# First layer of two mixtures of experts in products of 64 weight columns, with 64 columns moved for an expert's short last tile

## What was changed

Each product of the first layer is made in two, for weight columns 0 to 63 and 64 to 127 of the block, which write the lower and the upper half of the partitions of the same accumulator. The table gets, for each expert, the number of blocks of 64 rows. Its upper bits are the number of whole tiles, its lowest bit tells whether a short tile (at most 64 rows) follows; that one has a second copy of the tile's body, in which the first layer moves 64 columns in place of 128.

```diff
+                link(vec.scalar_tensor_tensor(out=tabs[phase][:, T_N, 2 * E:3 * E], in0=pad_[:, 0:E], scalar=float(BLK - 1),
+                                              in1=begun[:, :], op0=ALU.add, op1=ALU.subtract))
+                link(vec.tensor_scalar(tabs[phase][:, T_N, 2 * E:3 * E], tabs[phase][:, T_N, 2 * E:3 * E], 6, None, ALU.arith_shift_right))
-                link(vec.scalar_tensor_tensor(out=tabs[phase][:, T_N, E:2 * E], in0=tabs[phase][:, T_CUM, 0:E], scalar=32.0,
-                                              in1=tabs[phase][:, T_N, 0:E], op0=ALU.mult, op1=ALU.add))
+                link(vec.scalar_tensor_tensor(out=tabs[phase][:, T_N, E:2 * E], in0=tabs[phase][:, T_CUM, 0:E], scalar=64.0,
+                                              in1=tabs[phase][:, T_N, 2 * E:3 * E], op0=ALU.mult, op1=ALU.add))
...
-                def hidden(js, slot):
+                def hidden(js, slot, n=P):
                     for j in js:
                         for c in range(DC):
-                            last = mm(hTp[j // 4][:, j % 4, :], w1s[slot][:, c, j * P:(j + 1) * P], xT[:, c, :],
-                                      start=(c == 0), stop=(c == DC - 1))
+                            for a in (0, P // 2):
+                                last = mm(hTp[j // 4][a:a + P // 2, j % 4, 0:n], w1s[slot][:, c, j * P + a:j * P + a + P // 2],
+                                          xT[:, c, 0:n], start=(c == 0), stop=(c == DC - 1))
...
-                        both = pe.value_load(tabs[phase][0:1, T_N, ds(eo * WSLOT + (E + slot), 1)], min_val=32, max_val=32 * 31 + 31)
-                        n_e = both & 31
-                        with pe.If(n_e > 0):
-
+                        both = pe.value_load(tabs[phase][0:1, T_N, ds(eo * WSLOT + (E + slot), 1)],
+                                             min_val=FIRSTS * 64, max_val=31 * 64 + 63)
+                        n_whole, n_half = (both & 63) >> 1, both & 1
+
+                        def weights_in(slot):
                             pe.wait_ge(w1_loaded[slot], eo * LOAD + (FIRSTLOAD + 2 * LOAD * phase))
                             carry()
                             pe.wait_ge(w2_loaded[slot], eo * LOAD + (FIRSTLOAD + 2 * LOAD * phase))
                             carry()
-                            with pe.Fori(0, n_e) as te:
-                                t = pe.snap(te + (both >> 5))
+
+                        with pe.If(n_whole > 0):
+                            weights_in(slot)
+                            with pe.Fori(0, n_whole) as te:
+                                t = pe.snap(te + (both >> 6))
                                 pe.sem_inc(p.weights_here, 1)
                                 tile(t, slot)
+                        with pe.If(n_half > 0):
+                            weights_in(slot)
+                            t = pe.snap((both >> 6) + n_whole)
+                            pe.sem_inc(p.weights_here, 1)
+                            tile(t, slot, n=BLK)
```

More of the change, by code:

```diff
@@ L1590, in weights_of, with tile @@
                     pe.sem_inc(p.weights_here, 1)
-                def tile(t, slot, late=False):
+                def tile(t, slot, late=False, n=P):
                     pe.wait_ge(p.x_copied, t + 1)
-                    hidden(range(0, 4), slot)
+                    hidden(range(0, 4), slot, n)
                     if phase == 0:
                         transpose_y(t)
-                        hidden(range(4, 6), slot)
+                        hidden(range(4, 6), slot, n)
                         chunk_logits(t)
-                        hidden(range(6, 7), slot)
+                        hidden(range(6, 7), slot, n)
                         add_logits(t)
-                        hidden(range(7, FC), slot)
+                        hidden(range(7, FC), slot, n)
                     else:
@@ L1605, in tile @@
                         carry()
-                        hidden(range(4, FC), slot)
+                        hidden(range(4, FC), slot, n)
                     if not late:
```

## The program it belongs to

```python
# first mixture: x (2304, 512), 8 experts, w1 (8, 512, 1024), w2 (8, 1024, 512), capacity 576
expert_idx = argmax(x @ w_gate); each expert takes its first `capacity` rows
h = np.maximum(np.einsum('ecd,edf->ecf', disp, w1), 0.0)
y = np.einsum('ecf,efd->ecd', h, w2)
out[i] = gate_w[i] * y[expert_idx[i], pos[i]]
# second mixture, same sizes, no capacity
do_compute = (x @ w_skip) > 0
for e in range(E):
    mask = e_idx == e
    h = np.maximum(xc[mask] @ w1[e], 0.0)
    y[mask] = gate_w[mask, None] * (h @ w2[e])
out = x.copy(); out[do_compute] = xc + y
```

## Baseline

| what | value |
|---|---|
| median of 3 runs | 663.76 us (662.78 to 664.03) |
| profiled execution, its own time | 663.4 us |
| its span in the profile | 661.8 us |
| TensorE matmul (PE) busy | 642.2 us, 97% |
| TensorE weight load (PEld) busy | 561.3 us, 85% |
| VectorE (DVE) busy | 370.6 us, 56% |
| ScalarE (ACT) busy | 268.5 us, 41% |
| share of the chain that ended last, PE | 82% |
| of it, line 1567 (first layer) | 32% |
| of it, line 1575 (second layer) | 25% |

### Profiler output for the unedited kernel

How to read it: one execution, slowest core, us unless ns; L and a number is a source line. 1 busy time by engine, 2 the same in 40 slices (tenths; PEclk the granted TensorE clock), 3 DMA queues, 4 the chain that set the end, 5 groups by cost and what they waited for, 6 DMA issues and landing times.

```text
span 661.8 us, 16469 instructions
## 1 busy us (share of the span) xinstructions
PE 642.2 (97%) x5360; PEld 561.3 (85%) x5361; DVE 370.6 (56%) x1033; ACT 268.5 (41%) x657; POOL 214.9 (32%) x336
## 2 busy tenths in 40 slices
PE   7999999999999999999999999999999999999997
PEld 6788777777778888999888889987889998999996
DVE  4887998997887533377444366335611561411144
ACT  4676666666652122255221144224121542321142
POOL 6654457457340322232222223221212321121112
PEclk7999999999999999999999999999999999999999
DMA  7845747536321658113511078850482789411101
GB/s 245 216 160 169 263 152 225 185 122 198 113 75 52 173 182 311 33 39 105 222 32 32 32 285 323 348 222 35 149 326 66 301 327 370 160 48 48 32 18 35
DMA packets 30621, 106.38 MB, mean 161 GB/s; under 512 B 7214, under 2 KB 7726, under 8 KB 28017
## 3 DMA queue, kind: packets, MB, share of 16 engines
q1 hardware_dynamic: 20512, 81.55, 34.8%
q0 software_dynamic: 8912, 22.36, 10.2%
q10 hardware_dynamic: 1152, 1.87, 0.9%
HBM read 83.96 MB, written 28.63 MB: 170 GB/s over the span
## 4 chain that ended last, share of the span: by engine, by line
PE 82%; DVE 7%; DMA 4%; issue 3%; POOL 2%; ACT 1%; ACTq 0%; POOLq 0%; DVEq 0%
PE ps L1567 32%; PE ps L1575 25%; PE ps L1472 6%; PE ps L1416 5%; PE ps L1447 4%; PE ps L1479 3%; DVE negmax L827 2%; DMA rows<-queue 2%; PE ps L1539 2%; PE ps L1407 2%; PE ps L1545 1%; PE ps L1440 1%; PE ps L1553 1%; DMA queue<-pad 1%; ACT probs L1242 1%
## 5 line engine op out<-in xcount | busy, mean ns | idle before, releaser
L1567 PE MATMUL ps<-xT,w 128*128 128x128 f32 x1344 | 159.5, 276 | 1.2 <-issue 1.0
L1567 PEld LDWEIGHTS ps<-xT,w 128*128 128x128 f32 x1344 | 155.2, 192 | 5.0 <-issue 3.0
L1575 PE MATMUL ps<-w_hi,hT_hi 128*128 128x512 f32 x256 | 104.6, 409 | 1.2 <-DVE hT_lo L1096 1.2
L1575 PE MATMUL ps<-w_lo,hT_hi 128*128 128x512 f32 x256 | 100.3, 392 | 0.0
L1575 PE MATMUL ps<-w_hi,hT_lo 128*128 128x512 f32 x256 | 99.9, 390 | 0.0
L1242 ACT ACTIVATE probs<-ps,negmax 128x128 f32<-128x128 f32 (+3 forms) x128 | 66.1, 525 | 50.6 <-DVE negmax L827 50.5
L1567 PE MATMUL ps<-xT,w_last 128*128 128x128 f32 x704 | 86.3, 277 | 0.0
L1567 PEld LDWEIGHTS ps<-xT,w_last 128*128 128x128 f32 x704 | 82.3, 192 | 3.0 <-issue 2.2
L1308 ACT ACTIVATE hT_hi<-ps 128x512 fp32r<-128x512 f32 x64 | 38.0, 593 | 115.1 <-PE ps L1567 115.1
L1096 DVE SCALAR_TENSOR_TENSOR hT_lo<-ps,hT_hi 128x512 fp32r<-128x512 f32 x64 | 44.2, 691 | 63.2 <-ACT hT_hi L1308 60.3
L544 POOL DMA_INDIRECT out<-xs,idxo x32 | 37.4, 1168 | 110.7 <-DVE xs L1129 103.2
(11 more groups left out here) (190 smaller groups left out, 964.7 us busy)
## 6 DMA issues: line engine op xcount, KB each, us to landing
w2all<-in_moe_w SPq DMA_DIRECT2D x10, 2048.0 KB, 13.3
w<-in_moe_w SPq DMA_DIRECT2D x7, 2048.0 KB, 8.3
rows<-queue POOLq DMA_DIRECT2D x36, 257.0 KB, 3.0
w2all<-in_moe_w SPq DMA_DIRECT2D x16, 512.0 KB, 6.9
w<-in_moe_w SPq DMA_DIRECT2D x12, 512.0 KB, 4.7
w_last<-in_moe_w SPq DMA_DIRECT2D x3, 2048.0 KB, 9.2
vn<-in_v SPq DMA_DIRECT2D x16, 320.0 KB, 3.1
out<-pad SPq DMA_DIRECT2D x4, 1152.0 KB, 7.8
```

The source lines that it names most:

```text
L1567: last = mm(hTp[j // 4][:, j % 4, :], w1s[slot][:, c, j * P:(j + 1) * P], xT[:, c, :], start=(c == 0), stop=(c == DC - 1))
L1575: last = mm(yp, h_[:, j, :].bitcast(f32r), w_[:, j, :].bitcast(f32r), start=(j + n == 0), stop=(j == FC - 1 and n == 2))
```

## Timing with the edit

New time over old: 1.0808, so slower.

The changed kernel takes 717.35 us (716.57 to 717.6, 4 runs) against 663.89 us (662.78 to 664.08) before: ratio 1.0808, 95% interval 1.0791 to 1.0824, 8% slower. The profiled execution has a span of 715.5 us against 661.8.

The account below looks back on a forecast made before the run. TensorE was taken to bound the mixtures. From 663.8 us, whole tiles took off 3 and short tiles 22, and the second branch added 3: 642 us, range 630 to 656.

Parts of the forecast that it names:

- The second branch and its jumps: In each expert's loop pass: second branch, its waits and jump, 16 of them guessed at 0.2 us each, 3 us added.
- Short tiles: First layer, at most 64 rows: two records at 30 ns replace one of 112 ns; 2.8 us each, eight tiles, 22 us saved.
- Whole tiles: First layer, 24 tiles: two records at 54 ns replace one of 112 ns; about 6 us saved, half trusted, 3 us.
- The pace of 54 ns: Spacing of the attention's products with 64 columns of weights, alternating halves, 128 columns moved; assumed for the first layer's halves.
- The strongest way to the other side: First layer's long runs: twice the instructions to fetch and issue, 70 ns pace, 43 us more, near 685 us; slower 0.09.
- The bound by TensorE: In the mixtures TensorE is busy 58.99 of 60 us, so savings in the first layer's products should come off the end.

## Afterwards

### Why the prediction was wrong

I forecast 642 us and a range of 630 to 656; it was 717.35 us. The main cause: TensorE, which bounds the kernel, waited at jumps for its own code. The second copy of the tile's body and twice the products in it made the first mixture's loop grow from 934 instructions of TensorE to 2866. The engine idled 53.3 us ahead of the first layer's products for that, against 1.0 us before, and 13 branches took 2.0 to 7.2 us each, where before the change every one took under 0.4 us. It has two parts. At a jump back and behind it, seven branches took 31.2 us, because the loop is too long for what the engine keeps: code that had run had to be fetched again. Six branches, 24.4 us, jumped over bodies to code that had not run yet, so it had to be fetched for the first time. The instruction queue moved 69 packets of 16 KB in place of 28; I estimate that the longer program alone accounts for about 17 of the 41 more (12 bodies with 128 instructions more and 8 new ones of up to 355, 256 to a packet), which leaves some 24 that were fetched again.

- **The second branch and its jumps, sized at 3 us (16 at 0.2 us): this step failed.** I priced the branch and not the code. A jump took 0.21 us only where its code was kept, and 2.0 to 7.2 us where it was not. The gaps and the slower tiles behind them cost about 67 us: 53 us idle, and about 14 us for the most part because the engine came back at half its clock (0.50 granted, 1.2 GHz). Two kernels with the short body for two of every four experts, which have the same branches, jumps and tiles and differ in whole or halved products for whole tiles, show that at the jump back length is what counts: with 1646 instructions in the loop the gap was 1.71 us and 33 packets were moved, with 2158 it was 17.79 us and 59 packets. With whole products and both bodies, 1842 instructions had a gap of 19.8 us, and 1714 (one product of the second layer left out) one of 18.8 us; 1586 (two left out) had 4.5 us and no slow branch in it. So the limit lies between 1586 and 1714 in kernels of one form, and above 1646 if the other form counts too. The Trainium skill, page "Runtime: NRT & Kernel Launch", section "Instruction fetch mechanics", gives 2048 instructions for PE; the runs show that a loop has to stay well under that. A shorter loop would not have saved the whole: its jumps forward in the first pass were dear in shorter loops too, 2.0 and 5.8 us with 1586 instructions.
- **Short tiles, eight at 2.8 us, 22 us: right.** There are seven and not eight, so the sum was near by some luck; each saves 2.65 us in the first mixture and about 3.2 us in the second, 21 us together. It does take the halves: with whole products, 64 records moving 64 columns took 7.25 us, against 3.95 us for 128 records in halves, which do the same work.
- **Whole tiles, 3 us faster: wrong in sign.** The pace of 54 ns was right, but it is just what one whole product takes, and in the first mixture halves and whole products alternate within a tile. A whole tile took 15.07 us against 14.46: 7 us over the 12 in its loop. The changes between the two kinds cost at least part of it (0.32 against 0.15 us from one product to the next); how much each one costs was not settled, since with halves in four of eight blocks the tile took 14.67 us, between both estimates.
- **The strongest way to the other side: the wrong mechanism.** It named twice the instructions, but as a slower pace of issue inside long runs, 70 ns. With one body in halves 64 records ran at 54 ns each, and that kernel took 675.5 us, 2% more than before, with 34 packets and no long gap. The added instructions hurt at jumps and not in a straight run.
- **The bound by TensorE: right, and it made the loss whole.** TensorE is busy 97% of the time before, so nothing hides its idle time.

What stays open: why one jump to code that is not there takes 2 to 7 us, when an instruction packet of the changed kernel took 1.2 us on the mean. The traffic of the weights is not shown to matter: with 42% fewer bytes moved in the longest gap it stayed, at 23.3 us. Fewer jumps shorten it: with one branch more, which passes an expert without tiles in one jump, 22.6 us became 16.8 us, and the second mixture's gap of 17.8 us became 16.8 us.

### What to carry to other kernels

Count the instructions of the busiest engine between the head and the end of a loop before a body is duplicated or a product is split, and compare the packets of the instruction queue before and after: more packets than the program's length needs mean that code is fetched again. Then look at the durations of the engine's branches: here a branch took 0.2 us where its code was there and microseconds where it was not. A special case for a rare tile pays only when its body fits beside the common one, and when no run of jumps lands on code that has not been fetched. Here a short body for two of every four experts, in the first mixture only, just came out even, 661.05 us against 661.58 us for the kernel without it.

### What the runs showed of the hardware

- A loop of 1646 instructions of TensorE ran from what the engine keeps, one of 1714 did not. The gap at the jump back was 1.7 us on one side and 16.8 to 28.0 us on the other.
- A taken branch of TensorE took 0.21 us where its target was kept. Where it had to be fetched, it took 1.6 to 7.7 us, also for code that ran for the first time.
- After such a gap the granted clock was 0.50 (1.2 GHz) for a few microseconds of work. When a short tile in whole products followed, it stayed there for all of it: 0.50 over 16 us in the kernel with a whole and a short body per expert and all products whole, while the same kind of tile without a gap ahead ran at 1.00.

```profile
551.00:567.00 16.00, 16.00 (x73) 15.61 (x73) 6.07 (x7) 5.96 (x8) 0.55 (x1) 0.50 0.78 308
598.50:605.50 7.00, 7.00 (x65) 7.00 (x65) 1.42 (x2) 1.23 (x2) 2.21 (x3) 1.00 0.72 290
```

- An fp32 product with 128 columns of weights takes as long with 64 columns moved as with 128, 113 and 112 ns a record. Two records with 64 columns of weights take 2 x 54 ns with 128 columns moved and 2 x 30 ns with 64. So with 64 columns moved the halves are the faster form, and with 128 moved neither is.
